# Row-packed score matmuls for two heads, and query tiles without zero padding, in an attention and MoE kernel

## The chip, the core and the metric

The kernel runs on one core of a Trainium2 chip. The metric is the device time in microseconds of one execution. The core has TensorE (PE, matrix products into PSUM banks), VectorE (DVE), ScalarE (ACT), GpSimd (POOL) and SyncE (SP); SyncE here only issues DMA transfers. The engines run side by side and meet at semaphores; each works through its own instructions in order.

## What is computed

Three parts follow each other; only the first is touched by the change.

```python
def _attn_ref(q, k, v, n_global, n_local):          # B=2, H=8, S=768, D=64
    scores = 1.0 / np.sqrt(D) * np.matmul(q, k.transpose(0, 1, 3, 2))
    rel = pos[:, None] - pos[None, :]
    is_global = pos[None, :] < int(n_global)        # 8
    is_local = (rel >= 0) & (rel < int(n_local))    # 96
    keep = is_global | is_local
    dist = np.where(is_global & ~is_local, float(n_local), np.abs(rel))
    scores = scores - slopes[:, None, None] * dist
    a = softmax of np.where(keep, scores, -1e9)
    return np.matmul(a, v)
...
x = attention, as (1536, 512)
x = _moe_ref(x, w_gate, w1, w2)      # 8 experts, Sinkhorn-balanced gates, ReLU
return _moe2_ref(x, w_in, w_out)     # dense feed-forward with a sigmoid gelu
```

## The kernel before

A query tile is 128 queries (P); a batch has six (QT), and there are two batches. Because only the first 8 keys and the last 96 count, each tile is scored against 256 keys: 128 "before" keys (32 global ones and 96 of the tile ahead) and its own 128. Heads go in pairs, four (HP) per tile: q and k are stored transposed with the 64 dimensions of an even head in partitions 0 to 63 and those of the odd head in 64 to 127. A matmul over all 128 partitions would add both heads' products. So `q_sb` has, for each pair, two blocks: block `a` holds head `a`'s queries in its half, and zeros in the other half. GpSimd (tile 0) and ScalarE (tiles 1 to 5) write these zeros once at the start, while DMA fills the other halves.

`scores(b, i, hp)` in TensorE's program makes one pair's scores into `bank[hp]`: head `a` in columns `a*256` to `a*256 + 255`. In tiles 0 and 1 (i < DIRECT) they are direct fp32 products, which the trace shows as two instructions each. From tile 2 on the operands are split into a rounded part (`split_hi`, ScalarE, L470) and a rest (`split_lo`, GpSimd, L374), both fp32r, and each head takes three products: hi with hi, hi with lo, lo with hi (L1390 to L1392). Tile 0 has no "before" keys, so everything in it is half as wide.

A pair then goes through these steps, on an engine each:

- VectorE, `biased` (L802): adds the bias, takes the maximum, writes `score`. It waits for that pair's scores (s_sc).
- ScalarE (L480): exponential of each head, with its sum. Between heads ScalarE also rounds q and k of the tile after next (`attention_round`, after heads 5 and 7), copies the last pair's probabilities (L460), and rounds the rows of the tile before (L450).
- TensorE, `turn` (L1414): transposes the probabilities into bank 4 or 5.
- VectorE, `take` (L814), or ScalarE for the last pair: copies them out as `probT`.
- TensorE, `outputs` (L1429): multiplies them with v into bank 6.

After a tile VectorE normalises bank 6 into `x_row` (L776), TensorE turns that (`turn_rows`, L1249, in the third step of the next tile), ScalarE and VectorE split it (L450, L786).

The order on TensorE is written out: step j (tile i, pair hp) is turn(j), scores(j + 3) (AHEAD = 3), outputs(j - 1), and in the third step of a tile turn_rows. VectorE's step j is take(j) and biased(j + 3), with the bias of a pair (L827, L835) computed just ahead of its first use. All first loads are issued by SyncE in the order counts, q, k, v of tile 0, gate, then tiles 1 and 2 together, tile 3, tiles 4 and 5, and the first weights.

The rest, ten experts' worth of feed-forward work in 40 pieces (`up_seven`, `down`), has the same code before and after.

```python
                    for j in range(PAIRS):
                        i, hp = divmod(j, HP)
                        turn(i, hp)
...
                        if j + AHEAD < PAIRS:
                            scores(b, (j + AHEAD) // HP, (j + AHEAD) % HP)
...
                        if j:
                            outputs((j - 1) // HP, (j - 1) % HP)
```

Of the kernel before, what the change touches and what calls it, by code (L numbers as in the profile page):

```python
# [12 lines left out]
P = 128  # L13
# [4 lines left out]
AHEAD = 3  # L18
# [6 lines left out]
def attention_moe_ffn(nc, qT, k_band, v_band, counts, w_gate, w_up, w_down, out, B, H, S, D, E):  # L25
# [6 lines left out]
    QT = S // P  # L32
    HP = H // 2
# [16 lines left out]
    with ctx:  # L50
# [23 lines left out]
        zero = sb(ctx, "zero", [P, 1])  # L74
# [15 lines left out]
        q_sb = sb(att, "q_sb", [P, QT, HP, 2, P])  # L90
# [39 lines left out]
        full_q = sb(full, "full_q", [P, H, P])  # L130
# [28 lines left out]
        s_pad = sem("s_pad")  # L159
        s_padr = sem("s_padr")  # L160
        s_zero = sem("s_zero")
# [79 lines left out]

        def quarters(w, j):
            return w[:, j % 2, 0:4, :, :].rearrange("p (i h) k n -> p i (h k) n", i=2)
# [18 lines left out]
        def split_of(parts, i):  # L262

            return parts[:, i % 2, :, :], parts[:, 2 + i % 2, :, :]

        def raw_of(i):
            return q_sb[:, i, :, :, :].rearrange("p h a n -> p h (a n)"), k_sb[:, i, :, :]
# [9 lines left out]
        def _(sp):  # L277
            sp.dma_start(cnt_i[:, :, :], counts.bitcast(I32).rearrange("(a n) w -> a n w", a=1)
                         .to_broadcast([P, 2, 2])).then_inc(s_counts, 16)
            def load(b, part):  # L280
# [10 lines left out]
            sp.dma_start(gate_raw[:, :, :], w_gate.rearrange("(k p) e -> p k e", p=P)).then_inc(s_graw, 16)  # L291
# [41 lines left out]
        def _(pool):  # L333
            nc.gpsimd.memset(zero[:, :], 0.0).then_inc(s_zero, 1)
# [84 lines left out]
        def _(act):  # L419
            act.wait_ge(s_zero, 1)  # L420
            for a in range(2):
                other = slice((1 - a) * D, (1 - a) * D + D)
                nc.scalar.copy(q_sb[other, 1:QT, :, a, :].rearrange("p t h n -> p (t h) n"),
                               zero[other, :].rearrange("p (t n) -> p t n", t=1)
                               .to_broadcast([D, (QT - 1) * HP, P])).then_inc(s_padr, 1)
# [28 lines left out]
            with act.If(banded_act):  # L454
# [9 lines left out]
                def attention_round(b, i, x):  # L464

                    if x == 0:
                        part = [i < tiles.stop for tiles in LOADS].index(True)
                        act.wait_ge(s_qk[part], b * 48 + 48)
# [3 lines left out]
                act.wait_ge(s_padr, 2)  # L472
# [231 lines left out]
        def _(dve):  # L704
# [902 lines left out]
```

## Time and profile before

| what | value |
|---|---|
| median of three runs | 1387.43 us (1385.86 to 1388.62) |
| the profiled execution | 1386.02 us, its span 1384.1 us |
| TensorE busy | 1365.0 us, 99% |
| VectorE, ScalarE, GpSimd busy | 876.3 us (63%), 505.3 us (37%), 404.6 us (29%) |
| chain of work that ended last | PE 95%, DVE 2%, ACT 1%, DMA 1%, issue 1% |
| attention, up to the last-but-one turning of x_row | 109.6 us |

The span runs from the first to the last instruction; 1.9 us of the profiled execution's time lie outside it. A share over the whole span is an average over stages, and attention is 8% of it, so it has to be read by stretches. Times of TensorE's single instructions include their passage through the array: the distance between the starts of two neighbours, not the duration, says what one costs in a row of many. The granted clock of TensorE stands as a share of full speed, where 1.00 is 2.4 GHz and 0.50 is 1.2 GHz.

### The profile page before, as it was taken

How to read it: one execution, taken by the hardware profiler on the slowest of the kernel's cores; microseconds unless marked ns; L12 is line 12 of the kernel's file. 1: busy time of each engine (PE TensorE's matmuls, PEld its weight loads, DVE VectorE, ACT ScalarE, POOL GpSimd, SP SyncE). 2: the span in 40 equal slices, each digit the busy share in tenths (PEclk: the TensorE clock that was granted, in tenths of full speed). 3: DMA queues.
4: the chain of work that ended last, by engine and by line, in shares of the span. 5: the costliest groups of instructions: out<-in, count | busy, mean ns of one | idle time of the engine just before them, and what ended most of it. 6: DMA issues, size and time to landing. Idle time of an engine off the chain costs nothing.

```text
span 1384.1 us, 21153 instructions
## 1 busy us (share of the span) xinstructions
PE 1365.0 (99%) x7222; PEld 1240.2 (90%) x7222; DVE 876.3 (63%) x1652; ACT 505.3 (37%) x1018; POOL 404.6 (29%) x294
## 2 busy tenths in 40 slices
PE   6999999999999999999999999999999999999999
PEld 6998999999999999999999999999999998888888
DVE  7675777555565655555565655555656678666666
ACT  7673432422233332222333322223323345343332
POOL 5242033332222233322222233322222210223320
PEclk9999999999999999999999999999999999999999
DMA  8421001110000001100000011100000010001102
GB/s 244 125 89 63 1 32 39 40 45 31 31 31 31 30 31 46 46 31 31 31 30 31 31 38 45 40 30 31 31 31 31 31 62 1 31 31 34 43 16 92
DMA packets 23473, 60.72 MB, mean 44 GB/s; under 512 B 2656, under 2 KB 9824, under 8 KB 22368
## 3 DMA queue, kind: packets, MB, share of 16 engines
q1 hardware_dynamic: 23392, 59.80, 12.2%
q8 instruction: 32, 0.52, 0.1%
q14 instruction: 49, 0.40, 0.1%
HBM read 56.64 MB, written 3.15 MB: 43 GB/s over the span
## 4 chain that ended last, share of the span: by engine, by line
PE 95%; DVE 2%; ACT 1%; DMA 1%; issue 1%; SPq 0%; POOL 0%; ACTq 0%; DVEq 0%; POOLq 0%
PE bank L1357 15%; PE bank L1359 15%; PE bank L1358 15%; PE bank L1298 14%; PE bank L1300 14%; PE bank L1301 14%; PE bank L1429 3%; PE bank L1414 1%; PE bank L1395 1%; DMA k_sb<-k_band 1%; PE bank L1391 1%; PE bank L1390 1%; PE bank L1392 1%; PE bank L1249 0%; PE bank L1528 0%
## 5 line engine op out<-in xcount | busy, mean ns | idle before, releaser
L1357 PE MATMUL bank<-w_hi,hid_hi 128*128 128x512 f32 x960 | 374.7, 390 | 1.4 <-DVE hid_lo L1007 1.3
L1359 PE MATMUL bank<-w_hi,hid_lo 128*128 128x512 f32 x960 | 373.8, 389 | 0.0
L1358 PE MATMUL bank<-w_lo,hid_hi 128*128 128x512 f32 x960 | 373.7, 389 | 0.0
L1085 DVE SCALAR_TENSOR_TENSOR acc<-bank,prob,acc 128x512 f32<-128x512 f32 x336 | 252.1, 750 | 177.8 <-PE bank L1359 177.5
L399 POOL TENSOR_TENSOR w_lo<-raw_up,w_hi 128x1024 fp32r<-128x1024 f32 x40 | 96.3, 2407 | 806.8 <-ACT w_hi L435 806.8
L1298 PE MATMUL bank<-xT_hi,w_hi 128*128 128x384 f32 x704 | 237.8, 338 | 3.0 <-ACT acc L603 1.2
L1301 PE MATMUL bank<-xT_hi,w_lo 128*128 128x384 f32 x704 | 236.5, 336 | 0.0
L1300 PE MATMUL bank<-xT_lo,w_hi 128*128 128x384 f32 x704 | 236.5, 336 | 0.0
L521 ACT COPY spare<-bank 128x384 f32<-128x384 f32 x72 | 34.5, 479 | 526.2 <-PE bank L1301 526.2
L1357 PEld LDWEIGHTS bank<-w_hi,hid_hi 128*128 128x128 f32 x960 | 180.2, 188 | 37.9 <-issue 2.1
L1359 PEld LDWEIGHTS bank<-w_hi,hid_lo 128*128 128x128 f32 x960 | 180.2, 188 | 37.7
L1358 PEld LDWEIGHTS bank<-w_lo,hid_hi 128*128 128x128 f32 x960 | 180.2, 188 | 35.9
L539 ACT ACTIVATE hid_hi<-bank 128x384 fp32r<-128x384 f32 x256 | 125.0, 491 | 159.9 <-DVE bank L1019 70.5
L996 DVE SCALAR_TENSOR_TENSOR hid_lo<-bank,hid_hi 128x384 fp32r<-128x384 f32 x256 | 141.7, 555 | 49.9 <-ACT hid_hi L539 39.5
L1298 PE MATMUL bank<-mixed_hi,w_hi 128*128 128x384 f32 x432 | 145.3, 336 | 0.0
L1300 PE MATMUL bank<-mixed_lo,w_hi 128*128 128x384 f32 x432 | 145.2, 336 | 0.0
L1301 PE MATMUL bank<-mixed_hi,w_lo 128*128 128x384 f32 x432 | 144.8, 335 | 0.0
L1298 PEld LDWEIGHTS bank<-xT_hi,w_hi 128*128 128x128 f32 x704 | 132.2, 188 | 6.9 <-issue 2.9
L1300 PEld LDWEIGHTS bank<-xT_lo,w_hi 128*128 128x128 f32 x704 | 132.1, 188 | 0.3 <-issue 0.2
L1301 PEld LDWEIGHTS bank<-xT_hi,w_lo 128*128 128x128 f32 x704 | 132.2, 188 | 0.0
L1081 DVE TENSOR_TENSOR acc<-bank,acc 128x512 f32<-128x512 f32 x120 | 79.9, 688 | 46.0 <-PE bank L1359 46.0
L1015 DVE TENSOR_TENSOR pair_sum<-bank,spare 128x384 f32<-128x384 f32 x72 | 40.1, 557 | 94.3 <-ACT spare L521 93.9
(137 smaller groups left out, 1662.1 us busy)
## 6 DMA issues: line engine op xcount, KB each, us to landing
raw_up<-w_up SPq DMA_DIRECT2D x40, 512.0 KB, 3.1
raw_dn<-w_down SPq DMA_DIRECT2D x40, 512.0 KB, 3.1
k_sb<-k_band SPq DMA_DIRECT2D x4, 1024.0 KB, 8.9
v_sb<-v_band SPq DMA_DIRECT2D x4, 1024.0 KB, 11.2
y<-acc SPq DMA_DIRECT2D x12, 256.0 KB, 2.3
q_sb<-qT SPq DMA_DIRECT2D x8, 256.0 KB, 6.4
q_sb<-qT SPq DMA_DIRECT2D x8, 128.0 KB, 3.0
k_sb<-k_band SPq DMA_DIRECT2D x2, 512.0 KB, 7.3
```

The lines of the kernel that those rows point to most:

```text
L399: pool.tensor_tensor(out=quarters(w1_lo, j), in0=raw_up[:, :, :].rearrange("p k (i n) -> p i k n", i=2), in1=f32(quarters(w1_hi, j)), op=A ...
L539: nc.scalar.activation(hidden(b, ORDER[n]), parts(j, b)[ORDER[n]], ACT.Relu).then_inc(s_hhi, 1)
L996: nc.vector.scalar_tensor_tensor(out=rest, in0=parts(j, b)[ORDER[n]], scalar=0.0, in1=first, op0=ALU.max, op1=ALU.subtract).then_inc(s_hlo, 1)
L1081: last = nc.vector.tensor_tensor(out=acc[:, i, :], in0=y, in1=acc[:, i, :], op=ALU.add)
L1085: last = nc.vector.scalar_tensor_tensor(out=acc[:, i, :], in0=y, scalar=share, in1=acc[:, i, :], op0=ALU.mult, op1=ALU.add)
L1298: pe.matmul(dst, hi, x_hi, start=(start and k == 0), stop=False, skip_group_check=again)
L1300: pe.matmul(dst, hi, x_lo, start=False, stop=False, skip_group_check=again)
L1301: last = pe.matmul(dst, lo, x_hi, start=False, stop=(stop and k == 1), skip_group_check=again)
L1357: pe.matmul(dst, hi, w2_hi[:, j % 2, f, :], start=(f == 0), stop=False)
L1358: pe.matmul(dst, hi, w2_lo[:, j % 2, f, :], start=False, stop=False)
L1359: last = pe.matmul(dst, lo, w2_hi[:, j % 2, f, :], start=False, stop=(f == 1))
L1429: last = pe.matmul(bank[6][:, h * D:(h + 1) * D], probT[:, hp % 2, a, side, :], v_sb[:, i, side, h * D:(h + 1) * D], start=(side == 0 or i ...
```

## The change

Scores. `q_sb` loses the block of zeros: a pair has one block with both heads, one in each half of the partitions, as k has. A head's matmul takes only the 64 partitions of its head, for q and for k. `scores(b, i, two)` now makes two pairs (2*two and 2*two + 1) at a time, with the two heads of a pair in alternate instructions and in different banks: `score_keys(h)` puts head h into bank `h // 4 * 2 + h % 2`, in its half `h // 2 % 2`. Each product of the three (or the direct one) is issued for both heads before the next. The number of matmuls is the same.

Order. TensorE issues a double set of scores in every second step (j odd, pairs j + 3 and j + 4) in place of one set in each. VectorE's `biased` waits for both pairs (s_sc to `h // 4 * 2 + 2`), since they share banks; its own order is unchanged. In the place below, TensorE from the middle of tile 2 on, before, the names are: L1414 turn, L1390 to L1392 scores, L1429 outputs, L1249 turn_rows.

```order
L1414 MATMUL bank<-ident,score 128x128 x4
L1383 REGISTER_ALU
L1390 MATMUL bank<-split_hi 128x256
L1391 MATMUL bank<-split_lo,split_hi 128x256
L1392 MATMUL bank<-split_hi,split_lo 128x256
L1390 MATMUL bank<-split_hi 128x256
L1391 MATMUL bank<-split_lo,split_hi 128x256
L1392 MATMUL bank<-split_hi,split_lo 128x256
L1423 REGISTER_ALU
L1429 MATMUL bank<-v_sb,probT 128x64 x4
L1249 MATMUL bank<-ident,x_row 128x128 x4
```

The same engine after the change, at the same place (L1404 turn, L1381 scores, L1419 outputs).

```order
L1404 MATMUL bank<-ident,score 128x128 x4
...
L1381 MATMUL bank<-split_hi 128x256 x2
L1381 MATMUL bank<-split_lo,split_hi 128x256 x2
L1381 MATMUL bank<-split_hi,split_lo 128x256 x2
L1381 MATMUL bank<-split_hi 128x256 x2
L1381 MATMUL bank<-split_lo,split_hi 128x256 x2
L1381 MATMUL bank<-split_hi,split_lo 128x256 x2
...
L1419 MATMUL bank<-v_sb,probT 128x64 x4
...
L1404 MATMUL bank<-ident,score 128x128 x4
...
L1419 MATMUL bank<-v_sb,probT 128x64 x4
```

One turn is followed by twelve matmuls, in six lots of two, and the next by none.

Data. Splitting q covers 512 columns instead of 1024, on ScalarE and on GpSimd. The zeroing on both goes, with its waits. q is loaded by one transfer over 128 partitions instead of two over 64. The first keys and the gate weights are issued from ScalarE's queue. SyncE at its start, before:

```order
L278 DMA cnt_i<-counts 128x4
L286 DMA q_sb<-qT 64x4x128 x2
L287 DMA k_sb<-k_band 128x4x128
L288 DMA v_sb<-v_band 128x512
L291 DMA gate_raw<-w_gate 128x4x8
L286 DMA q_sb<-qT 64x8x128 x2
L287 DMA k_sb<-k_band 128x2048
```

and after:

```order
L279 DMA cnt_i<-counts 128x4
L285 DMA q_sb<-qT 128x512
L288 DMA v_sb<-v_band 128x512
L285 DMA q_sb<-qT 128x1024
L287 DMA k_sb<-k_band 128x2048
```

ScalarE at its start, after:

```order
L415 DMA k_sb<-k_band 128x4x128
L416 DMA gate_raw<-w_gate 128x4x8
L418 ACT_TABLE_LOAD
L418 CAST gates<-gate_raw 128x4x8
L273 TENSOR_LOAD banded
```

Two issues moved to ScalarE, and of each two q transfers one is left. A path that these inputs don't take (other counts, no band) was changed in the same manner, and is cut here.

```diff
-        q_sb = sb(att, "q_sb", [P, QT, HP, 2, P])
+        q_sb = sb(att, "q_sb", [P, QT, HP, P])
...
+        def score_keys(h):
+
+            return bank[h // 4 * 2 + h % 2][:, :].rearrange("p (x s n) -> p x s n", x=2, s=2)[:, h // 2 % 2, :, :]
...
-            return parts[:, i % 2, :, :], parts[:, 2 + i % 2, :, :]
+            return parts[:, i % 2, :, 0:P], parts[:, 2 + i % 2, :, :]
...
-                for a in range(2):
-                    rows = slice(a * D, a * D + D)
-                    sp.dma_start(q_sb[rows, tiles, :, a, :], qT[b, rows, tiles]).then_inc(s_qk[part], 16)
-                sp.dma_start(k_sb[:, tiles, :, keys], k_band[b, :, tiles, :, keys]).then_inc(s_qk[part], 16)
+                sp.dma_start(q_sb[:, tiles, :, :], qT[b, :, tiles]).then_inc(s_qk[part], 16)
+                if b or part:
+                    sp.dma_start(k_sb[:, tiles, :, keys], k_band[b, :, tiles, :, keys]).then_inc(s_qk[part], 16)
...
-            for a in range(2):
-                pool.memset(q_sb[(1 - a) * D:(1 - a) * D + D, 0, :, a, :], 0.0).then_inc(s_pad, 1)
-            pool.wait_ge(s_pad, 2)
...
-            act.wait_ge(s_zero, 1)
-            for a in range(2):
-                other = slice((1 - a) * D, (1 - a) * D + D)
-                nc.scalar.copy(q_sb[other, 1:QT, :, a, :].rearrange("p t h n -> p (t h) n"),
-                               zero[other, :].rearrange("p (t n) -> p t n", t=1)
-                               .to_broadcast([D, (QT - 1) * HP, P])).then_inc(s_padr, 1)
+            act.dma_start(k_sb[:, LOADS[0], :, P:2 * P], k_band[0, :, LOADS[0], :, P:2 * P]).then_inc(s_first, 16)
+            act.dma_start(gate_raw[:, :, :], w_gate.rearrange("(k p) e -> p k e", p=P)).then_inc(s_graw, 16)
...
-                    dve.wait_ge(s_sc, n * HP + h // 2 + 1)
+                    dve.wait_ge(s_sc, n * HP + h // 4 * 2 + 2)
...
-                        in0=bank[h // 2][:, :].rearrange("p (a s n) -> p a s n", a=2, s=2)[:, h % 2, blocks, :],
+                        in0=score_keys(h)[:, blocks, :],
...
-                def scores(b, i, hp):
-
-                    pe.wait_ge(s_tt, (b * QT + i) * H + (2 * hp + 2))
+                def scores(b, i, two):
+
+                    pe.wait_ge(s_tt, (b * QT + i) * H + (4 * two + 4))
...
-                    for a in range(2 if i >= DIRECT else 0):
-                        (q_hi, k_hi), (q_lo, k_lo) = split_of(split_hi, i), split_of(split_lo, i)
-                        dst, head = bank[hp][:, a * 2 * P:(a + 1) * 2 * P], slice(a * P, (a + 1) * P)
-                        pe.matmul(dst, q_hi[:, hp, head], k_hi[:, hp, :], start=True, stop=False)
-                        pe.matmul(dst, q_hi[:, hp, head], k_lo[:, hp, :], start=False, stop=False)
-                        last = pe.matmul(dst, q_lo[:, hp, head], k_hi[:, hp, :], start=False, stop=True)
...
+                    (q_hi, k_hi), (q_lo, k_lo) = split_of(split_hi, i), split_of(split_lo, i)
+                    for hp in (2 * two, 2 * two + 1):
+                        for m, (q, k) in enumerate(((q_hi, k_hi), (q_hi, k_lo), (q_lo, k_hi)) if i >= DIRECT else ((None, None),)):
+                            for a in range(2):
+                                rows = slice(a * D, a * D + D)
+                                if i >= DIRECT:
+                                    last = pe.matmul(score_keys(2 * hp + a).rearrange("p s n -> p (s n)"),
+                                                     q[rows, hp, :], k[rows, hp, :], start=(m == 0), stop=(m == 2))
+                                else:
+                                    last = pe.matmul(score_keys(2 * hp + a)[:, blocks, :], q_sb[rows, i, hp, :],
+                                                     k_sb[rows, i, hp, :].rearrange("p (s n) -> p s n", s=2)[:, blocks, :],
+                                                     start=True, stop=True)
+                        last.then_inc(s_sc, 1)
...
-                        if j + AHEAD < PAIRS:
-                            scores(b, (j + AHEAD) // HP, (j + AHEAD) % HP)
-                        else:
+                        at = j // 2 + 2
+                        if j % 2 and at < PAIRS // 2:
+                            scores(b, at // 2, at % 2)
+                        elif j % 2:
```

## Rows read from the trace of the kernel before

**Rows 1.** Busy time by stretch; its columns:
```profile
core 0: us, PE busy (x) PEld busy (x) DVE busy (x) ACT busy (x) POOL busy (x), PEclk, DMA share, GB/s
13.50:23.75 10.25, 9.21 (x50) 8.10 (x51) 8.12 (x23) 7.23 (x20) 4.85 (x2) 0.83 1.09 268
23.75:52.51 28.76, 28.74 (x254) 28.48 (x255) 22.50 (x85) 21.14 (x64) 14.42 (x6) 1.00 0.58 196
52.51:60.73 8.22, 8.19 (x74) 8.01 (x74) 5.85 (x25) 5.12 (x18) 0.00 (x0) 1.00 0.11 47
60.73:76.14 15.41, 14.85 (x119) 14.10 (x118) 11.08 (x47) 12.93 (x40) 7.44 (x4) 1.00 0.67 184
76.14:101.80 25.66, 25.66 (x230) 25.53 (x230) 18.62 (x70) 19.12 (x58) 11.38 (x5) 1.00 0.10 43
140.00:1384.10 1244.10, 1238.14 (x6254) 1121.49 (x6252) 778.23 (x1319) 415.31 (x768) 350.86 (x256) 1.00 0.09 34
```

**Rows 2.** TensorE in order of time, one tile; start us, us, engine, line:
```profile
43.92 0.61 PE L1249 MATMUL bank<-ident,x_row 128*128 128x128 f32 x4
44.36 0.60 PE L1414 MATMUL bank<-ident,score 128*128 128x128 f32 x4
44.72 0.36 PE L1390 MATMUL bank<-split_hi 128*128 128x256 f32 x1
44.92 0.28 PE L1391 MATMUL bank<-split_lo,split_hi 128*128 128x256 f32 x1
...
45.52 1.00 PE L1429 MATMUL bank<-v_sb,probT 128*128 128x64 f32 x8
46.36 0.65 PE L1414 MATMUL bank<-ident,score 128*128 128x128 f32 x4
...
52.51 0.61 PE L1249 MATMUL bank<-ident,x_row 128*128 128x128 f32 x4
```

**Rows 3.** TensorE in order of time, direct scores of the second batch:
```profile
65.19 1.03 PE L1395 MATMUL bank<-k_sb,q_sb 128*128 128x256 f32 x4
66.05 0.55 PE L1429 MATMUL bank<-v_sb,probT 128*128 128x64 f32 x4
```

**Rows 4.** TensorE in order of time, around the turning of the logits:
```profile
125.07 0.34 PE L1300 MATMUL bank<-xT_lo,w_hi 128*128 128x384 f32 x1
125.24 0.34 PE L1301 MATMUL bank<-xT_hi,w_lo 128*128 128x384 f32 x1
125.51 0.92 PE L1268 MATMUL bank<-ident,spare 16*128 16x16 f32 x12
126.36 0.44 PE L1298 MATMUL bank<-xT_hi,w_hi 128*128 128x384 f32 x1
126.64 0.34 PE L1300 MATMUL bank<-xT_lo,w_hi 128*128 128x384 f32 x1
```

**Rows 5.** The start: SyncE's issues, TensorE, VectorE, GpSimd in order of time; one stretch:
```profile
1.20 1.38 SPq L286 DMA_DIRECT2D q_sb<-qT  x2
...
5.63 0.62 SPq L287 DMA_DIRECT2D k_sb<-k_band  x1
...
13.50 1.65 PE L1395 MATMUL bank<-k_sb,q_sb 128*128 128x256 f32 x4 [2.03 <-DMA k_sb<-k_band]
14.95 0.95 PE L1429 MATMUL bank<-v_sb,probT 128*128 128x64 f32 x4
...
16.71 3.03 DVE L827 SCALAR_TENSOR_TENSOR bias<-dist,masked 128x256 f32<-128x256 f32 x2
...
16.93 2.53 POOL L374 TENSOR_TENSOR split_lo<-k_sb,split_hi 128x1024 fp32r<-128x1024 f32 x1
...
14.00:15.00 1.00, 1.00 (x4) 0.74 (x4) 0.00 (x0) 1.00 (x4) 0.39 (x1) 0.50 1.10 287
```

**Rows 6.** ScalarE in order of time, steady tile and second batch:
```profile
44.65 0.59 ACT L450 CAST xT_hi<-bank 128x512 f32 x1 [1.65 <-PE bank L1249]
...
46.13 0.57 ACT L460 COPY probT<-bank 128x512 f32<-128x512 f32 x1
...
72.28 1.04 ACT L470 CAST split_hi<-q_sb 128x1024 fp32r<-128x1024 f32 x1
```

More of the change, by code:

```diff
@@ L73, in attention_moe_ffn @@
         ones = sb(ctx, "ones", [P, P])
-        zero = sb(ctx, "zero", [P, 1])
         lmax_diag = sb(ctx, "lmax_diag", [P, P])
@@ L129, in attention_moe_ffn @@
         full_probT = sb(full, "full_probT", [P, QT, P])
-        full_q = sb(full, "full_q", [P, H, P])
+        full_q = sb(full, "full_q", [P, HP, P])
         full.close()
@@ L467, in attention_round @@
                         part = [i < tiles.stop for tiles in LOADS].index(True)
-                        act.wait_ge(s_qk[part], b * 48 + 48)
+                        act.wait_ge(s_qk[part], b * 32 + 32)
                         act.wait_ge(s_sc, b * QT * HP + (i - 1) * HP)
                     nc.scalar.copy(split_of(split_hi, i)[x], raw_of(i)[x]).then_inc(s_shi, 1)
-                act.wait_ge(s_padr, 2)
                 with act.Fori(0, B) as b:
@@ L880, in _ @@
                 PER_TILE = 8 + 5 * H
[L881 to L882 removed]
+                dve.wait_ge(s_first, 16)
                 with dve.Fori(0, B) as b:
@@ L885, in _ @@
                         n = b * QT + i
-                        for s in s_qk:
-                            dve.wait_ge(s, b * 48 + 48)
+                        for part, s in enumerate(s_qk):
+                            dve.wait_ge(s, b * 32 + (32 if part else 16))
                         done = [2]
@@ L1376, in to_first_piece @@
                 up_plain(0, 0, 0, between=between)
-            pe.wait_ge(s_pad, 2)
             banded_pe = path(pe)
             with pe.If(banded_pe):
-                def scores(b, i, hp):
-                    pe.wait_ge(s_tt, (b * QT + i) * H + (2 * hp + 2))
+                def scores(b, i, two):
+                    pe.wait_ge(s_tt, (b * QT + i) * H + (4 * two + 4))
                     blocks = slice(0, 2) if i else slice(1, 2)
-                    if i >= DIRECT and hp == 0:
+                    if i >= DIRECT and two == 0:
@@ L1393, in scores @@
-                    for a in range(2 if i < DIRECT else 0):
-                        dst = bank[hp][:, :].rearrange("p (a s n) -> p a s n", a=2, s=2)[:, a, blocks, :]
-                        last = pe.matmul(dst, q_sb[:, i, hp, a, :],
-                                         k_sb[:, i, hp, :].rearrange("p (s n) -> p s n", s=2)[:, blocks, :],
-                                         start=True, stop=True)
-                    last.then_inc(s_sc, 1)
-                pe.wait_ge(s_qk[0], 48)
-                for hp in range(AHEAD):
-                    scores(0, 0, hp)
+                    (q_hi, k_hi), (q_lo, k_lo) = split_of(split_hi, i), split_of(split_lo, i)
@@ L1403, in _ @@
+                pe.wait_ge(s_qk[0], 16)
+                pe.wait_ge(s_first, 16)
+                for two in range(2):
+                    scores(0, 0, two)
                 with pe.Fori(0, B) as b:
@@ L1447, in _ @@
                             with pe.Else():
-                                pe.wait_ge(s_qk[0], 96)
-                                scores(1, 0, j + AHEAD - PAIRS)
+                                pe.wait_ge(s_qk[0], 48)
+                                scores(1, 0, at - PAIRS // 2)
                         for part in range(1, len(LOADS)):
@@ L1469, in _ @@
                         for h in range(H):
+                            rows = slice(h % 2 * D, h % 2 * D + D)
                             for part, blocks in ((0, slice(0, 4)), (1, slice(4, QT))):
                                 dst = bank[part][:, 0:(blocks.stop - blocks.start) * P]
-                                last = pe.matmul(dst.rearrange("p (j n) -> p j n", n=P), full_q[:, h, :],
-                                                 k_sb[:, blocks, h // 2, P:2 * P], start=True, stop=True)
+                                last = pe.matmul(dst.rearrange("p (j n) -> p j n", n=P), full_q[rows, h // 2, :],
+                                                 k_sb[rows, blocks, h // 2, P:2 * P], start=True, stop=True)
                             last.then_inc(s_fsc, 1)
```

17 lines of the change are left out of this document (5 added, 12 removed).

## The prediction

> **What bounds the kernel now.** I read the stretches first. From 140 us to the end TensorE is busy for 1238.14 of 1244.10 us [rows 1]; the change touches nothing there, so whatever attention gains or loses reaches the end whole. Attention is the part before 109.60. Its stretches differ. In 23.75 to 52.51 and 76.14 to 101.80 TensorE is busy for 28.74 of 28.76 us and 25.66 of 25.66 us, while VectorE has 22.50 and 18.62 and ScalarE 21.14 and 19.12 [rows 1]: TensorE alone is the bound, and each ns of its work counts. In 52.51 to 60.73 it is nearly so (8.19 of 8.22), and I count what follows 101.80 with them. In 60.73 to 76.14, the first tiles of the second batch, TensorE has gaps and ScalarE is busy for 12.93 of 15.41 us: there ScalarE's order decides. Before 23.75 it is neither: up to 13.50 TensorE waits for data and for the first results, and in the 10.25 us behind it works for 9.21 at a mean granted clock of 0.83 [rows 1].
>
> Then I read TensorE's own rows for one query tile [rows 2]. From one turning of x_row (43.92) to the next (52.51) is 8.59 us. In it stand per head pair four transposes (0.44 us, as 43.92 to 44.36 shows), six score matmuls at a spacing of 0.12 (44.92 to 45.52 holds five), which is 0.72, and eight probability-times-v instructions (45.52 to 46.36, 0.84, so 0.105 each); once per tile 0.44 for x_row. The step from transposes to scores shows as 0.36 and 0.20; together with 5 x 0.12 this is the same sum, 1.16. Four pairs give 4 x (0.44 + 0.72 + 0.84) + 0.44 = 8.44, and 0.15 are slips.
>
> **Term 1, the packed fp32r scores.** Two pairs (a group) cost 2 x 0.72 = 1.44 us now. The group has twelve matmuls again, same 128 stationary columns and 256 moving columns, but each uses 64 rows, and neighbours use different halves and different banks. So the count is unchanged; all hangs on the spacing s, and on what it costs to go from full to half arrays and back, twice per tile. No row before shows two matmuls side by side. Bounds for s: 0.060, if pairs run entirely together (0.12 / 2); 0.12, if they don't. The nearest row is the only one with a part of the rows: the 16-row turning of the logits, twelve in 0.85 us, s = 0.071, its 128-column weight load included [rows 4]. I take 0.071. The switch: the matmul before that group began at 125.24 and takes 0.17 like the one from 125.07, so 125.41 would have been free, and the group began at 125.51, 0.10 later; the first one behind it (126.36) had its follower at 126.64, 0.28 instead of 0.17, 0.11 later [rows 4]. I take 0.20 in all, with 0 as the other end. A packed group is then 12 x 0.071 + 0.20 = 1.05, a saving of 0.39 (ends: 0.72 saved at s = 0.060 and no switch cost; 0.20 lost at s = 0.12 with it).
>
> That switch is also in the Trainium skill, "TensorEngine Tiling (Array Packing)", Key Properties: a change of tiling mode, unlike a change of tile, drains the engine. It speaks against this change, which makes two such changes per group. The trace agrees as far as it goes, with the two gaps of 0.10 and 0.11; a group without the drain would be 0.85 and with it 1.05.
>
> There are 32 fp32r pairs (four tiles of two batches). One is scored before 23.75 and two late in 60.73 to 76.14; the other 29, or 14.5 groups, lie where TensorE is the bound. 14.5 x 0.39 = 5.7 us saved. A tile's period falls from 8.59 by 2 x 0.39 to 7.8. The other engines must keep up: VectorE's work per period is 22.50 / 28.76 x 8.59 = 6.7 and ScalarE's 6.3. The tightest path is that after x_row is turned (44.36): ScalarE rounds it (44.65), does two exponentials, and is ready at 46.13 [rows 6], 1.77 us; TensorE needs those exponentials after one transpose set, a group and an output set, 0.44 + 1.05 + 0.84 = 2.33, and even with a group of 0.72 it is 2.00. So TensorE stays the bound. VectorE's wait for a group instead of a pair (L802) is covered: the even pair waits for its neighbour's 0.5 us, and its transposes come three steps later.
>
> **Term 2, the direct fp32 scores** (tiles 0 and 1). Four instructions of 256 columns take 0.86 us (65.19 to 66.05) [rows 3]; eight in a group 1.72, packed 0.86 + 0.20. But tile 1 is scored before 23.75 in batch 0 and in 60.73 to 76.14 in batch 1, where ScalarE leads. What counts there is that rounding q for the split takes half of its 1.04 us [rows 6], since the zero half is gone: 0.5 us for each of two tiles, 1.0 saved (ends 0 and 2.0, the latter with TensorE's gaps closing too). GpSimd's rest of q halves as well, and it waits for ScalarE anyhow: 0. The 128-column scores of tile 0 (52.51 to 60.73) give 0.1.
>
> **Term 3, the start.** Zeroing q on ScalarE and GpSimd goes: 0, as both finish before the first keys are used. First keys from ScalarE's queue: VectorE's count tests and the branch set the first biased score, so 0 to 0.3. But SyncE issues fewer and fuller transfers: now the keys of tiles 1 and 2 are issued at 5.63 and TensorE sits 2.03 us for them until 13.50 [rows 5]. Four issues ahead of them go away (twice one of two q transfers, the first keys, the gate), each near 0.69 us (1.38 for two) [rows 5], so they go out some 2.5 us earlier, and q lands in rows of 512 elements or more instead of 128. I take a landing 2 us earlier. VectorE is not ready before 13.5, so 1.5 of this is kept. Behind it, in 13.50 to 23.75, TensorE ran at a granted clock of 0.50 (14 to 15 us) after that idle stretch, which is the lower of its two levels, 1.2 GHz; its four-instruction score set took 1.45 instead of 0.86 [rows 3, 5]. With a shorter idle and packed sets I expect 1.5 less. A VectorE bias step (16.71) took 3.03 us, and GpSimd's subtraction began at 16.93 and ended at 19.46 [rows 5]: where such pieces meet again is open, 2.3 us either way. Term 3: 3.0 saved, ends 1.0 and 5.5.
>
> **Sum.** 5.7 + 0.1 + 1.0 + 3.0 = 9.8 off the profiled 1386.0 gives 1376.2. The median of the runs is 1387.4, 1.4 above the profiled one, so 1377.6.
>
> **Rivals.**
> 1. Weight loads do not run side by side. The eight output instructions have only 64 moving columns, and yet stand 0.105 apart [rows 2]; the score matmuls with 256 columns stand 0.12 apart. If 0.105 is a full weight load, and the two halves' loads go one after the other, s = 0.105 and a group is 12 x 0.105 + 0.20 = 1.46: nothing saved in term 1 (14.5 x 0.02 = 0.3 lost). Sum 3.0 + 1.0 - 0.3 = 3.7 saved: 1383.7. Against it: the 0.071 of rows 4 holds a 128-column load too, of few rows.
> The Trainium skill, "TensorE: Matmul & The Clock Gate", LDWEIGHTS, has this rule: a load's time goes by its columns, not its rows, at columns / 1.2 ns, which is 107 ns for 128. The 0.105 agrees; the 0.071 does not.
> 2. All goes ideally: s = 0.060, switches hidden, no meeting of VectorE and GpSimd. 14.5 x 0.72 = 10.4, and 5.5 and 1.5: 17.4 saved, 1370.
> 3. The change doesn't do what it says: halves run one after the other at 0.12, with switches. 14.5 x 0.20 = 2.9 lost, 1.0 saved by ScalarE, 2.5 at the start: 0.6 saved, 1386.8.
> 4. Slower: a half's load cannot pass under its own matmul, nor under the other's. Then s = 0.105 + 0.107 = 0.212, a group 2.74, 1.30 lost, x 14.5 = 18.9, less 4.0 of the rest: 15 lost, 1402. It decides from the spacing at which 14.5 x (12 s + 0.20 - 1.44) passes the 4.0 saved elsewhere: s = 0.126. Against it: full loads pass under matmuls now, or the spacing could not be 0.12.
>
> **How the numbers follow.** The forecast (1374 to 1382) has 0.45, since the only row with part arrays shows it; rival 1 has 0.27, rival 2 0.13, rival 3 0.08, rival 4 0.07. The range of 1371 to 1385 holds the first two and most of rival 2, and leaves out rivals 3 and 4 and edges, 0.19. About 0.2%, 2.8 us, can be told from no change, so faster is below 1384.7: the forecast, rival 2, and three quarters of rival 1, 0.78. Within 0.2%: rival 3 and the rest of rival 1, less an edge, 0.14. Slower: 0.08.
>
> **What would show it.** Term 1: score starts within a pair nearly equal, pairs 0.14 apart, a group of 1.05, a tile period of 7.8. Rival 1: pairs 0.21 apart, period still 8.6. Rival 3: single starts 0.12 apart. Rival 4: over 0.126. Term 2: ScalarE's q rounding near 0.55 and the two stretches after 60.73 shorter by 0.5 each. Term 3: the first 256-column score near 11.5 and the first full tile some 3 us before its time now. Were the period short and TensorE waiting for exponentials or for x_row, my claim that the others keep up would be wrong.

## The result, and the profile after

The changed kernel takes 1379.38 us (median of 4 runs, 1379.19 to 1383.79) against 1388.03 for the kernel before in the same call (1385.86 to 1388.93): a ratio of 0.9947 (0.9933 to 0.9960), so 0.5% faster. Twelve more runs in a later call (`a0_after_again`) gave 1381.84, with 1386.80 for before (23 runs): 0.9975 (0.9961 to 0.9989). That spread is part of the result: the changed kernel's executions there lie between 1378.9 and 1388.4 us, those of before between 1385.6 and 1388.8.

The forecast was 1377.6 in a range of 1371 to 1385. The direction and the cost of a group of scores came out near the forecast; the start did not, and something that I had not priced, stretches of attention at the lower clock, makes executions differ.

The profiled execution of the changed kernel took 1383.79 us (span 1381.7). Its stretches, with the columns of [rows 1]:

```profile
core 0: us, PE busy (x) PEld busy (x) DVE busy (x) ACT busy (x) POOL busy (x), PEclk, DMA share, GB/s
13.50:23.75 10.25, 7.78 (x60) 6.57 (x59) 10.08 (x26) 4.56 (x15) 3.80 (x3) 1.00 1.01 413
23.75:52.51 28.76, 27.31 (x221) 24.86 (x219) 19.98 (x75) 19.39 (x60) 9.66 (x5) 0.82 0.23 72
76.14:101.80 25.66, 25.66 (x254) 23.54 (x253) 19.94 (x78) 20.26 (x65) 9.30 (x5) 1.00 0.05 22
...
25.62:35.86 10.24, 10.24 (x52) 9.46 (x52) 4.92 (x19) 5.55 (x17) 3.62 (x2) 0.50 0.01 2
35.86:46.10 10.24, 10.24 (x103) 9.41 (x102) 8.32 (x33) 8.14 (x25) 3.65 (x2) 1.00 0.09 28
```

The third row is the change at work: TensorE is full as before, and does 254 matmuls where [rows 1] had 230. The first row shows VectorE, not TensorE, busy for 10.08 of 10.25 us. The last two rows are the surprise: for 10.24 us the granted clock was 0.50, the lower level of 1.2 GHz, and TensorE did 52 matmuls, against 103 in the next stretch of equal length. The kernel before had such a stretch too, but of 3.41 us (13.97 to 17.38) and behind its idle start [rows 5].

The execution profiled in `a0_after_again` (1379.43, span 1377.4) shows no fall: its clock rose to the higher level at 23.17 and stayed, so it is the one to set against before (1386.02, span 1384.1). I call it undisturbed. Cut at the turnings of x_row that open a tile, in us:

| stretch | before | changed, undisturbed | saved | first profile of the change |
|---|---|---|---|---|
| start to the first turning | 26.68 | 26.69 | 0.0 | 27.34 |
| three tiles | 25.83 | 23.32 | 2.5 | 27.31 |
| one tile, next batch's first scores | 8.22 | 7.51 | 0.7 | 7.51 |
| first two tiles of batch 2 | 15.41 | 13.57 | 1.8 | 13.57 |
| three tiles | 25.66 | 23.32 | 2.3 | 23.32 |
| last tile of attention | 7.79 | 7.41 | 0.4 | 7.40 |
| all behind it | 1274.5 | 1275.6 | -1.1 | 1275.3 |
| span | 1384.1 | 1377.4 | 6.7 | 1381.7 |

The first profile differs from the undisturbed one by 4.0 us in the first three tiles, where its clock was at 0.50.

One tile in TensorE's order of time, which answers to [rows 2]:

```profile
46.87 0.61 PE L1238 MATMUL bank<-ident,x_row 128*128 128x128 f32 x4
47.32 0.60 PE L1404 MATMUL bank<-ident,score 128*128 128x128 f32 x4
47.85 0.39 PE L1381 MATMUL bank<-split_hi 64*128 64x256 f32 x2
48.07 0.28 PE L1381 MATMUL bank<-split_lo,split_hi 64*128 64x256 f32 x2
48.19 0.28 PE L1381 MATMUL bank<-split_hi,split_lo 64*128 64x256 f32 x2
...
48.55 0.28 PE L1381 MATMUL bank<-split_hi,split_lo 64*128 64x256 f32 x2
48.76 1.10 PE L1419 MATMUL bank<-v_sb,probT 128*128 128x64 f32 x8
49.70 0.61 PE L1404 MATMUL bank<-ident,score 128*128 128x128 f32 x4
50.14 1.00 PE L1419 MATMUL bank<-v_sb,probT 128*128 128x64 f32 x8
```

Its weight loads, of the same stretch:

```profile
47.85 0.19 PEld L1381 LDWEIGHTS bank<-split_hi 64*128 64x128 f32 x2 [0.17 <-DVE neg_max L792]
47.96 0.19 PEld L1381 LDWEIGHTS bank<-split_lo,split_hi 64*128 64x128 f32 x2
48.08 0.19 PEld L1381 LDWEIGHTS bank<-split_hi,split_lo 64*128 64x128 f32 x2
```

Two heads' products stand in one row (x2), and such rows follow each other every 0.12 us, the spacing that one full-array product had: 0.060 each, the ideal. The loads of both halves go together too. The price is at the edges. The four transposes before a group take 0.53 to the next start where 0.44 is usual (+0.09); the first two products 0.22 for 0.12 (+0.10); the last row 0.21 (+0.09); the outputs 0.94 for the 0.84 of the next pair (+0.10). That is 0.38 for one excursion (full arrays to half arrays and back), where I had 0.20. A group is 0.72 + 0.38 = 1.10 (forecast 1.05), a tile 7.77 (7.8).

The start, VectorE and GpSimd in order of time:

```profile
12.38 1.27 POOL L369 TENSOR_TENSOR split_lo<-q_sb,split_hi 128x512 fp32r<-128x512 f32 x1 [0.48 <-ACT split_hi L461]
12.62 1.18 DVE L814 TENSOR_SCALAR masked<-keep 128x256 f32<-128x256 f32 x1
...
13.84 2.92 DVE L817 SCALAR_TENSOR_TENSOR bias<-dist,masked 128x256 f32<-128x256 f32 x2
14.09 2.38 POOL L369 TENSOR_TENSOR split_lo<-k_sb,split_hi 128x1024 fp32r<-128x1024 f32 x1 [0.44 <-ACT split_hi L461]
...
22.24 1.27 POOL L369 TENSOR_TENSOR split_lo<-q_sb,split_hi 128x512 fp32r<-128x512 f32 x1 [5.76 <-ACT split_hi L461]
22.27 1.85 DVE L817 SCALAR_TENSOR_TENSOR bias<-dist,masked 128x256 f32<-128x256 f32 x2
```

The first scores of 256 columns did start at 11.58, as forecast (11.5). But the same two steps of VectorE take 0.75 when GpSimd is idle, and the mask 0.28: here they take 2.92, 1.85 and 1.18, so VectorE loses 4.2 us in three meetings. Before, [rows 5] had one meeting, 3.03 for 0.75, 2.3 lost. The Trainium skill, "SBUF — State Buffer", SBUF: two separate sides, says that VectorE operations with two SBUF inputs and GpSimd's lock one pair of ports against each other for a whole instruction; the 2.92, beside GpSimd's 2.38, agrees.

### The profile page after: what moved, and what is told of

It reads as the page before. It is cut to its first block, busy times and chain, and to the rows that moved or that the text cites. A ratio compares the mean times of both kernels' runs of the same rounds, so it can differ in the third digit from the quotient of the medians.

```text
span 1381.7 us, 21135 instructions
## 1 busy us (share of the span) xinstructions
PE 1360.7 (98%) x7222; PEld 1229.5 (89%) x7222; DVE 878.1 (64%) x1652; ACT 497.8 (36%) x1016; POOL 398.7 (29%) x291
## 4 chain that ended last, share of the span: by engine, by line
PE 95%; DVE 3%; issue 1%; ACT 1%; DMA 0%; POOL 0%; DVEq 0%; ACTq 0%; POOLq 0%
PE bank L1347 15%; PE bank L1346 15%; PE bank L1348 15%; PE bank L1287 14%; PE bank L1290 14%; PE bank L1289 14%; PE bank L1419 3%; PE bank L1404 1%; PE bank L1381 1%; DVE bias L817 0%; PE bank L1238 0%; PE bank L1519 0%; PE bank L1250 0%; DVE bank L991 0%; DVE hid_lo L996 0%
## 5 line engine op out<-in xcount | busy, mean ns | idle before, releaser
L1287 PE MATMUL bank<-xT_hi,w_hi 128*128 128x384 f32 x704 | 237.3, 337 | 3.1 <-ACT acc L593 1.2
L1287 PE MATMUL bank<-mixed_hi,w_hi 128*128 128x384 f32 x432 | 145.9, 338 | 0.0
L1287 PEld LDWEIGHTS bank<-xT_hi,w_hi 128*128 128x128 f32 x704 | 132.2, 188 | 7.1 <-issue 3.2
```

What stands on the lines that cost most here:

```text
L1287: pe.matmul(dst, hi, x_hi, start=(start and k == 0), stop=False, skip_group_check=again)
```

## The experiments

Lines in the diffs are those of the changed kernel. e5, e6, e10 and e11 ran on another chip than the other experiments; before took 1386.64 us there and 1386.7 to 1386.8 beside the others, so their times can be set side by side with the 1378.9 to 1388.4 of the changed kernel, which was not run on that chip.

**The changed kernel again**, twelve runs, to see its spread beside e1 to e3.

> The changed kernel once more, unaltered, so that the others have it on the same chip. Theory: where TensorE's granted clock stays at full speed after the start, about 1379.3 us and a tile period of 7.77 us; an execution with a stretch of some 10 us at half clock in attention, as in the profile shown, is 4.4 us longer, 1383.8. Rival: the spread between 1379.2 and 1383.8 has nothing to do with the clock; then executions with the same clock differ by as much.

Measured: 1381.84; five of the twelve lie above 1383, and those have mean granted clocks of 0.993 to 0.996, while the three lowest (1378.93 to 1379.51) have 1.000. The clock goes with most of the spread. The rest, as 1381.50 at 1.000, can be a low pace ahead of the first clock record, which the mean doesn't count (e2 below).

**One head after the other** (e1): is it the order of issue that puts the halves side by side?

```
                     for hp in (2 * two, 2 * two + 1):
-                        for m, (q, k) in enumerate(...):
-                            for a in range(2):
+                        for a in range(2):
+                            for m, (q, k) in enumerate(...):
```

> The changed kernel, but within a pair all three products of the even head come first and then the three of the odd head, so that neighbours are mostly in the same half of the array. Same instructions, same banks. Theory (the gain comes from two neighbours in different halves running side by side): starts within a head 0.12 us apart, only the change of head overlaps, so a set of twelve takes about 1.2 to 1.4 instead of 0.72 plus switches, a tile period of 8.7 to 9.1 instead of 7.77, and over 14.5 sets some 7 to 10 us more than the changed kernel, 1387 to 1390. Rival (half arrays are faster whatever the order): no change, 1379.3.

Measured: 1381.57 (12 runs), ratio 0.9977 (0.9960 to 0.9993), the changed kernel's own. My theory fell. TensorE in order of time:

```profile
44.36 0.60 PE L1404 MATMUL bank<-ident,score 128*128 128x128 f32 x4
44.89 0.39 PE L1381 MATMUL bank<-split_hi 64*128 64x256 f32 x2
45.11 0.29 PE L1381 MATMUL bank<-split_lo,split_hi 64*128 64x256 f32 x2
45.23 0.28 PE L1381 MATMUL bank<-split_hi,split_lo 64*128 64x256 f32 x2
45.35 0.29 PE L1381 MATMUL bank<-split_hi 64*128 64x256 f32 x2
```

The program issues three products of the even head, then three of the odd one; the records show the first of each beside each other, then the second, then the third. So the odd head's first product starts though the even head's second and third, issued before it, have not begun. The tile period is 7.79 us (43.91 to 51.70), where the changed kernel has 7.77. The Trainium skill, "TensorE: Matmul & The Clock Gate", The mechanism ("What overlaps and what doesn't"), says that matmuls start and end strictly in program order; these rows differ, and the measurement decides.

**One pair per excursion** (e2): four excursions a tile instead of two, with the same products, prices one excursion.

```
-                for hp in (2 * two, 2 * two + 1):
+                for hp in [2 * two + pair for pair in pairs]:
...
-                        if j % 2 and at < PAIRS // 2:
-                            scores(b, at // 2, at % 2)
+                        if at < PAIRS // 2:
+                            scores(b, at // 2, at % 2, (pair,))
```

> The changed kernel, but one pair's scores in each step (pair j + 4) instead of two in every second step: twice as many changes between full and half arrays, all else the same. Theory (a change to halves and back costs 0.38 us, seen in the profile after as 0.09 + 0.10 before and in a set and 0.09 + 0.10 behind it): a tile period of 7.77 + 2 x 0.38 = 8.5, and 5.5 us more over 14.5 extra sets, 1384.8. Rival (the 0.38 is not a cost of the change but of waits and queues): period 7.8, 1379.3.

Measured: 1392.07 (6 runs), 1.0045 (1.0029 to 1.0061), slower than before. Stretches of one tile each:

```profile
30.13:45.73 15.60, 15.60 (x77) 13.38 (x78) 6.49 (x24) 6.55 (x20) 3.63 (x2) 1.00 0.00 0
88.19:96.75 8.56, 8.56 (x79) 7.36 (x78) 6.08 (x24) 6.56 (x20) 3.53 (x3) 1.00 0.02 8
```

The second row prices two more excursions at 8.56 - 7.77 = 0.79, 0.4 each, as the edges above do. The Trainium skill, "TensorEngine Tiling (Array Packing)", Key Properties, says that a change of mode drains the engine; both readings agree. The first row is one tile at half pace with TensorE never idle. Its PEclk column says 1.00 because this execution has no clock record before 48.43; the spacings are nearly twice the usual ones until then. Its third turning of x_row, at 55.63, comes 13.4 us after that of the undisturbed profile (42.23), by pace and excursions together. That is most of the 19.2 us that this execution (1398.68) loses; four of the six lost less.

**Four pairs per excursion** (e7): one excursion a tile. Saves 0.38 if TensorE is all that counts.

```
-                        if j % 2 and at < PAIRS // 2:
-                            scores(b, at // 2, at % 2)
+                        if hp == 2 and i + 1 < QT:
+                            scores(b, i + 1, 0)
+                            scores(b, i + 1, 1)
```

> The changed kernel, but all four pairs of the next tile are scored in one set of 24 in the third step of a tile: one change to halves and back per tile instead of two. Theory (0.4 us per change, and TensorE the bound): period 7.77 - 0.4 = 7.35 where the others keep up, 3 us less in all, 1376.5. Rival (VectorE gets its first scores a step later and holds TensorE): period not under 7.77, and VectorE's work or a wait for exponentials stands in the chain; 1380 or more.

Measured: 1395.72 (4 runs), 1.0052 (1.0035 to 1.0069), slower; its rival held. TensorE over one tile:

```profile
84.81 0.61 PE L1238 MATMUL bank<-ident,x_row 128*128 128x128 f32 x4
...
87.25 0.65 PE L1404 MATMUL bank<-ident,score 128*128 128x128 f32 x4 [0.55 <-ACT score L470]
...
89.67 1.10 PE L1419 MATMUL bank<-v_sb,probT 128*128 128x64 f32 x8 [0.37 <-DVE x_row L766]
...
93.71 0.50 PE L1238 MATMUL bank<-ident,x_row 128*128 128x128 f32 x3
```

The period is 8.90. With all scores in one place TensorE waits for ScalarE's exponentials (0.55) and VectorE's x_row (0.37). Of the three sizes tried, one, two and four pairs per excursion, two is the best here.

**Even heads only** (e8): the fp32r products of the odd heads are left out (tile 2 on), so those scores are stale.

```
-                            for a in range(2):
+                            for a in range(1 if i >= DIRECT else 2):
```

> The changed kernel, but from tile 2 on the odd heads' three score products are left out (their scores are what the bank held before), so a set has six matmuls in one half of the array. Theory (the odd half runs beside the even one and costs nothing): spacing 0.12, a set still 0.72 plus its switches, tile period 7.77 as before. Rival (the halves take turns at 0.06 each): a set of six takes 0.36 plus switches, period 7.77 - 2 x 0.36 = 7.05.

Measured: 1402.24 (6 runs, 1385.44 to 1411.51), 1.0095 (1.0061 to 1.0130). Two of its stretches (us, PE busy, PEclk, DMA share, GB/s):

```profile
22.40:36.05 13.65, 13.15 (x58) 0.50 0.12 47
83.60:91.36 7.76, 7.76 (x66) 1.00 0.00 0
```

The second row shows that the odd head's half costs no time: without it a tile still takes 7.76. The first is 13.65 us at the lower clock, and four of the six runs have mean granted clocks of 0.984 (1399.18 us) down to 0.975 (1411.51 us). The kernel with fewer products is the slower one, and its time goes with the clock.

**Bias before the rests** (e3): GpSimd's first rest waits until VectorE's mask and bias of the second tile are done, so that the two don't meet.

```
+                            if i == DIRECT and x == 0:
+                                pool.wait_ge(s_tab, 18)
                             pool.wait_ge(s_shi, tile * 2 + (x + 1))
...
+                        if (j + AHEAD) % HP == 2:
+                            pair_bias(3)
```

> The changed kernel, but GpSimd waits with its first subtraction (split rest of tile 2) until VectorE has computed the bias of all pairs, and the bias of pair 3 is computed with that of pair 2. Nothing is left out. Theory (VectorE instructions that read and write only SBUF stand still while GpSimd's subtraction runs: 12.62 took 1.18, 13.84 took 2.92, 22.27 took 1.85, 4.2 us in all over their usual 0.28, 0.75, 0.75): the three have their usual times, the first turning of x_row comes 2 to 3.5 us earlier, total 1376 to 1377.5. Rival (the start is held by something else, TensorE at half clock or the data): VectorE's instructions shorten but the first turning of x_row stays within 0.5 us and the total too, 1379.3; or the later rests hold TensorE and it gets slower.

Measured: 1377.91 (6 runs), 0.9940 (0.9927 to 0.9953). VectorE:

```profile
12.89 0.28 DVE L816 TENSOR_SCALAR masked<-keep 128x256 f32<-128x256 f32 x1
13.21 0.76 DVE L819 SCALAR_TENSOR_TENSOR bias<-dist,masked 128x256 f32<-128x256 f32 x2
```

The steps are back at their usual time, so the meetings were GpSimd's doing. The profiled execution (1381.36) was at half pace up to 29.94, and the gain at the start can't be read from it; the four lowest runs, 1377.44 to 1377.93, are 1 to 2 us under the three lowest of the changed kernel, at or just above the upper end of what the theory gave.

**Bias before the rest of k alone** (e11): the same wait, but GpSimd's rest of q goes first. The kernel that its expectation calls the same is e10, further down.

> The same without any unused matmul: only GpSimd's rest of k of tile 2 waits for all pair biases. Theory: undisturbed executions at 1376.5 to 1377.5, 2 us under the changed kernel's 1379, as VectorE's bias steps lose 0.9 instead of 4.2 us; but some executions with a half-clock stretch, 3 to 9 us longer. Rival (the fill matters for nothing): the same distribution as with fill.

Measured: 1378.34 (5 runs), 0.9940 (0.9927 to 0.9953). The first turning of x_row comes at 25.50, 1.2 us before the 26.69 above; the undisturbed executions, 1377.74 to 1378.43, missed the theory's 1376.5 to 1377.5. Moved back, the rest of k meets another step of VectorE:

```profile
19.25 2.36 POOL L371 TENSOR_TENSOR split_lo<-k_sb,split_hi 128x1024 fp32r<-128x1024 f32 x1 [5.21 <-DVE bias L819]
...
19.81 1.83 DVE L758 TENSOR_SCALAR exp_eps<-exp_sum 128x8 f32<-128x8 f32 x1
```

**Can filler keep the clock up?** Three kernels put matmuls of the identity into an unused bank. e4 has eleven ahead of the first scores:

```
+            pe.wait_ge(s_tab, 1)
+            for _ in range(11):
+                pe.matmul(bank[7][:, 0:P], ident[:, :], ident[:, :], start=True, stop=True)
```

> The changed kernel, with eleven unused fp32 matmuls of the identity into bank 7 while TensorE waits for the counts at the start (about 2 to 7 us). Theory (the changed kernel's spread of 1379 to 1388 comes from stretches of attention at half clock, and these from how TensorE is used in the first 15 us): TensorE is at full clock for its first score set (16 instructions in about 1.8 rather than 2.1 us, and the 256-column set at 11.6 in 1.07 instead of 2.0), and most executions lie at 1378 to 1380. Rival (the clock rises and falls later whatever the start): the first sets are fast, but executions at 1384 to 1388 come as often as in the unaltered one, 5 of 12.

Measured: 1380.76 (12 runs, 1378.65 to 1387.70), 0.9960 (0.9947 to 0.9973). Its stretches (columns of [rows 1]):

```profile
5.08:8.49 3.41, 1.48 (x17) 1.31 (x17) 2.57 (x14) 0.22 (x1) 0.53 (x1) 1.00 1.08 409
8.49:18.73 10.24, 8.75 (x45) 6.15 (x41) 9.59 (x35) 5.46 (x21) 7.28 (x10) 0.50 1.02 414
18.73:25.56 6.83, 4.81 (x44) 3.85 (x40) 6.69 (x22) 3.51 (x14) 1.27 (x1) 1.00 0.85 344
25.56:32.38 6.82, 5.92 (x32) 5.36 (x32) 3.44 (x15) 4.93 (x16) 2.36 (x1) 0.50 0.00 0
```

The clock rose early, at 5.08, and fell twice all the same; two of the twelve took over 1383, where five of the changed kernel's twelve did, too few to tell the two apart. e9 adds e3's wait and two such matmuls ahead of each of the first six transposes:

> Three things on the changed kernel: the eleven unused matmuls at the start, two more ahead of each of the first six steps of batch 0, and GpSimd's first rests only after all pair biases. Theory (clock and the meeting of VectorE and GpSimd are the two losses of the start): no execution with a long half-clock stretch, all within 1375.5 to 1378. Rival (idle gaps between 15 and 25 us are not what lets the clock fall): some executions at 1381 and more, as with the bias change alone (two of six).

Measured: 1380.54 (5 runs), 0.9953 (0.9940 to 0.9966). In its profile the clock still fell at 23.32, shortly after TensorE had waited for GpSimd:

```profile
21.94 0.39 PE L1389 MATMUL bank<-split_hi 64*128 64x256 f32 x2 [2.81 <-POOL split_lo L371]
```

e10 takes e11's wait instead, and four more fillers ahead of that gap:

> The changed kernel with unused fp32 identity matmuls into bank 7 (eleven at the start, two ahead of each of the first six steps of batch 0, four more in the sixth step, where TensorE waited 2.8 us in the kernel with fill and bias change), and GpSimd's rest of k of tile 2 only after all pair biases, its rest of q at once. Theory (a clock fall follows a gap on TensorE between 15 and 25 us, and each costs 3 to 9 us): no execution falls, all within 1375.5 to 1378, which beats both kernels. Rival (array use in attention is too near the edge whatever the start): falls come later in attention, spread to 1381 and over as in the kernels with one of the two.

Measured: 1381.10 (9 runs), 0.9964 (0.9949 to 0.9980). A gap was left at the same place, of 1.57 us:

```profile
21.50 0.39 PE L1389 MATMUL bank<-split_hi 64*128 64x256 f32 x2 [1.57 <-POOL split_lo L371]
```

The profiled execution (1377.88) was at the higher level from 7.30 on all the same, with the first x_row at 25.34. But two of the nine took 1387, at mean granted clocks of 0.992, and four more 1381.0 to 1381.4 at 0.997. Filler doesn't prevent the falls; the theories of e4, e9 and e10 fell.

**First keys and gate from SyncE again** (e5): the move of the two DMAs alone undone.

```
-                if b or part:
+                if True:
...
+            sp.dma_start(gate_raw[:, :, :], w_gate...).then_inc(s_graw, 16)
...
-            act.dma_start(k_sb[:, LOADS[0], :, P:2 * P], ...).then_inc(s_first, 16)
-            act.dma_start(gate_raw[:, :, :], ...).then_inc(s_graw, 16)
```

> The changed kernel with the first keys and the gate issued by SyncE again, in their former places. Theory (the first biased score hangs on VectorE's tests of the counts, so these transfers' queue sets nothing): first biased score at 8.2 to 8.6 us, first 256-column scores at 11.5 to 12.2, undisturbed executions at 1379 +- 0.7. Rival (the move to ScalarE's queue brings the start forward): 1 us later or more. Counter-rival (three queues' transfers at once delayed the counts, which landed 0.4 us later after the change): 0.4 us earlier.

Measured: 1380.13 (4 runs, lowest 1378.07), 0.9946 (0.9932 to 0.9961), not to be told from the changed kernel. The first 256-column scores start 0.8 later than the 11.58 above:

```profile
12.37 1.22 PE L1382 MATMUL bank<-k_sb,q_sb 64*128 64x256 f32 x4 [0.44 <-DMA k_sb<-k_band]
```

but VectorE is the later one there, so the 0.8 is worth nothing. The first x_row even stands at 26.29, 0.4 before the 26.69 of the undisturbed profile, as the counter-rival had it, though not by earlier counts (they are read at 4.11, against 3.98): with later data VectorE's mask is back at 0.28, and its first two pairs of bias steps lose 1.0 and 0.7 in the meetings. The move of the two DMAs to ScalarE's queue gained nothing that these runs show.

**q rounded twice** (e6): ScalarE's copy of q is repeated, which gives back the 0.5 us per tile of Term 2.

```
+                    if x == 0:
+                        nc.scalar.copy(split_hi[:, i % 2, :, P:2 * P], raw_of(i)[x])
                     nc.scalar.copy(split_of(split_hi, i)[x], raw_of(i)[x]).then_inc(s_shi, 1)
```

> The changed kernel with an extra copy of q (512 columns) on ScalarE ahead of each rounding of q, 0.55 us each, so ScalarE has what it had before. Theory (ScalarE's order decides only in the first two tiles of the second batch): the periods there, 6.31 and 7.26 us, get 0.4 to 0.6 longer each, those of 7.77 stay, in all 1 us more than the changed kernel. Rival (TensorE bounds there too): all periods stay. Other rival (with the shorter period ScalarE has become a bound everywhere): 7.77 becomes 8.2 or more.

Measured: 1378.15 (4 runs), 0.9935 (0.9921 to 0.9950). ScalarE in order of time:

```profile
61.25 0.61 ACT L462 CAST split_hi<-q_sb 128x512 fp32r<-128x512 f32 x1
61.76 0.62 ACT L463 CAST split_hi<-q_sb 128x512 fp32r<-128x512 f32 x1
```

The copies are there, and the two tiles take 57.24 to 63.55 and on to 70.81, 13.57 in all, as without them: the theory fell, its first rival held. At the start the later rest of k made VectorE's meetings cheaper, by accident:

```profile
13.31 1.84 DVE L819 SCALAR_TENSOR_TENSOR bias<-dist,masked 128x256 f32<-128x256 f32 x2
...
16.21 1.76 DVE L819 SCALAR_TENSOR_TENSOR bias<-dist,masked 128x256 f32<-128x256 f32 x2
```

It lost 1.1 and 1.0 there, not 4.2, and its first x_row stands at 24.95, 1.7 earlier than in the undisturbed profile. More work on ScalarE made the kernel start sooner. e3, e6 and e11 have the lowest medians, all within 0.5 us of each other, and beat both kernels, though by less over the changed one than its executions differ among themselves.

## Why the prediction was right or wrong

**TensorE as the bound of attention: right, once the start is over.** In 76.14 to 101.80 it is busy throughout, before and after, and what a tile saves reaches the end, but for 1.1 us.

**Term 1, 5.8 forecast: right in mechanism, and in size by two errors that nearly cancel.** A full tile's period fell by 0.81 us (2.51 and 2.34 over six tiles; forecast 0.79), and with 0.7 and 0.4 in the two tiles beside them that is 5.9. The step that I had from the 16-row transposes [rows 4], a spacing of 0.071, was too dear: 0.060 measured. The switch of 0.20 was too cheap: 0.38 at the edges, 0.4 from e2. I had read the gaps before the first and behind the second side of a short excursion and missed that each side costs twice. The rows of before could have told me, since 0.85 / 12 is an average over the edges too. Two narrow windows into that group begin with its third and its eleventh instruction:

```profile
125.66 0.52 PE L1268 MATMUL bank<-ident,spare 16*128 16x16 f32 x6
126.16 0.27 PE L1268 MATMUL bank<-ident,spare 16*128 16x16 f32 x2
```

They start 0.50 apart, 0.062 for each of the eight steps; the rest of the 0.85 lies at the two inner edges, the last of them 0.14 long (126.22 to 126.36). So the two errors are partly one: some 0.1 of the switch stood in the step. Here a group gives 1.44 - 1.10 = 0.34, two 0.68, and most of the 0.15 of slips went too. Rival 1 (loads one after the other) falls by the load rows; rivals 3 and 4 by the 0.12 per two.

**The other engines keep up: right at two pairs per excursion,** and e7 shows how near the edge it is: with four, waits of 0.55 and 0.37 stand in a tile of 8.90.

**Term 2, 1.0 forecast: 1.8 measured in those two tiles, and the reason was wrong.** The rounding did fall to 0.6 from 1.04, but e6 gives it back and the stretch stays 13.57. ScalarE was busy for 12.93 of 15.41 there, and I took it for the bound, though TensorE was busy for 14.85. In the changed kernel ScalarE's extra 0.6 is free there, and TensorE is busy for 13.44 of 13.57 in the undisturbed profile. What is left is TensorE's own saving, which I had counted at nothing in this stretch: two direct groups at 1.07 instead of 1.72, one fp32r group, and one of 128 columns at 0.65 instead of 0.89 are 2 x 0.65 + 0.34 + 0.24 = 1.9 for the 1.8. That is argued from durations; no run undoes these alone.

**Term 3, 3.0 forecast: 0.0 measured; this step failed.** Its first part came true: k_sb of the later tiles is issued at 2.60 instead of 5.63, and the first 256-column scores start at 11.58. It was then VectorE's turn, and the earlier data let GpSimd's rests start earlier, right under VectorE's mask and bias. I had left the meeting open at 2.3 either way; it took 4.2 instead of 2.3. e3 shows the mask and the first pair of bias steps at 0.28 and 0.76 once GpSimd is held back, and e11 1.2 us won from it. The counts of the mask also came later: the first biased score stands at 8.59, 8.21 before. And I had counted on 1.5 us from a faster clock. It wasn't faster: the first direct group took 2.01 us to the next start, where the same group takes 1.07 at 66.25. Yet this is worth little: e10, at the higher level from 7.30, has its first x_row at 25.34, and e11, with the same waits and its rise only at 20.10, at 25.50. The 0.16 between them is what VectorE read its counts earlier (4.06 against 4.22). VectorE sets the start.

**Behind attention, 0 forecast: 1.1 given back.** TensorE waits 1.75 us ahead of a matmul at 122.71 ("issue", L1287) where before had 0.94 at the like place (129.69), which is 0.8 of the 1.1. What holds it was not tried and stays open.

**The clock was not in the forecast** beyond the start. I had read the 0.50 of [rows 5] as what an idle start leaves behind and expected less of it. It can come later, with TensorE full, and costs half of its own length: 10.24 us at 0.50 did what 5.2 do at 1.00. e2 and e8 have more of it, the one with more excursions and the other with half of each set left out; e4, e9 and e10 show that filler at the start doesn't stop it. What lets the clock fall stays open. With it the later ratio of 0.9975 can be read: the lowest three runs are 1378.9 to 1379.5 there and 1379.2 to 1379.4 in the first call, and what differs is the share of disturbed ones.

So the sum of 9.8 came out as 7.8 - 1.1 = 6.7 between the two profiles. The forecast missed by less than those 3.1, by 1.8 us, because it added 1.4 for the median of before over its profile, and the changed kernel's first median (1379.38) is that of its undisturbed executions, with nothing to add. That the number fell inside the range is partly luck: Term 3 gave nothing, Term 2 gave more than forecast for another reason, and three of the first four executions were undisturbed. Over the twelve later runs the medians differ by 5.0 us, half of the forecast 9.8.

## What to carry to other kernels

Two contractions over 64 rows shared TensorE here at no cost in time, in both orders of issue tried, where several pairs stood together: count 0.4 us for each excursion to half arrays and back, and check that the engines it starves can wait that long. Data that lands earlier also starts its consumers earlier: look at which engine they will meet. The busiest engine of a stretch with gaps isn't its bound until its extra work lengthens the stretch.

## What the runs showed of the hardware

- Matmuls in the two halves of TensorE's array need not start in the order of issue: products issued as three and three ran as pairs at 0.12 us, like products issued in turn (e1), and the records of weight loads come in such pairs too.
- One excursion into half-array work and back costs 0.38 us in four parts of about 0.1, two on each side; doubling the number of excursions prices one at 0.4 (e2).
- Leaving out the odd heads' fp32r products made the kernel slower, 1402.24 us against 1381.84, with mean granted clocks down to 0.975 (e8).
- The granted-clock column shows 1.00 up to an execution's first clock record even where the spacings are nearly doubled (15.60 us for a tile of 8.56, e2).
- GpSimd's subtraction of 2.38 us turned a 0.75 us pair of VectorE steps into 2.92.
